# Moving the gate sort, two row scalings and the slot table in an attention and mixture-of-experts kernel

## What was changed

`sort_gates(0)` moves from the end of step 13 on TensorE to step 14, between its scores and its state products. On DVE the scaling of tiles 2 and 3 moves ahead of the low parts of tiles 0 and 1. `all_slots` moves from the end of the first slot into the second, ahead of its fifth block; the scaling of tiles 6 and 7 moves from the second slot's first two blocks to the end of the first slot, and that of tiles 8 to 11 up by two blocks each. The three matmuls on zeros ahead of the first slot are left out.

```diff
@@ DVE
+            gated_rows(2)
             sorted_lo(0)
+            gated_rows(3)
             sorted_lo(1)
-            gated_rows(2)
-            gated_rows(3)
             w_lo_part(0, 0, 0)
             sorted_lo(2)
             sorted_lo(3)
@@ DVE, slot
                 for j in range(J1):
-                    if index == 1 and j < NTB:
-                        gated_rows(NTB + j)
+                    if index == 1 and j < NTB - 2:
+                        gated_rows(NTB + 2 + j)
+                    if index == 1 and j == NTB - 2:
+                        all_slots()
@@ DVE, slot
                     if index == 0 and j == 7:
-                        all_slots()
                         sorted_gates(1)
+                        gated_rows(NTB)
+                        gated_rows(NTB + 1)
                     if index == 1 and 1 <= j <= NTB:
                         sorted_lo(NTB + j - 1)
@@ TensorE, attention steps
                     if t == 10:
                         logit_transposes(0)
+                    if t == 14:
+                        sort_gates(0)
                     state_products(t)
@@ TensorE, attention steps
                 if t == 12:
                     sort_ids(0)
-                if t == 13:
-                    sort_gates(0)
                 if t == NH - 1:
@@ TensorE, ahead of the slots
-            keep_warm(3, BO)
             pe.wait_ge(s_xl, 4)
             slot(0, SLOT, 0)
```

## The computation

```python
# decayed linear attention in blocks of 64 (2 batches, 8 heads, head size 64)
intra = (q_b @ k_b.T * Dmask) @ v_b
out_b = intra + (q_b * lam_pow) @ kv_state
kv_state = lam_block * kv_state + (k_b * rev_pow).T @ v_b
# top-1 mixture of 8 experts, hidden size 1024
logits = x @ w_gate + modality_bias[modality_id]
e = argmax(logits); gate = softmax(logits)[e]
out = gate * (relu(x @ w1[e]) @ w2[e])
# dense layer, hidden size 2048
h = x @ w_in
out = (h * clip(h + 3, 0, 6) / 6) @ w_out
```

## Baseline

| | before |
|---|---|
| median of 3 runs | 488.22 us (487.96 to 488.43) |
| profiled execution, its own time | 488.99 us |
| span of its trace | 487.2 us |
| PE (TensorE matmul) busy | 473.2 us, 97% |
| DVE busy | 251.1 us, 52% |
| ACT busy | 204.9 us, 42% |
| POOL busy | 51.7 us, 11% |
| granted clock of TensorE, mean | 0.999 |
| expert weights, 512 KB, median from issue to landing | 4.3 us |

### Its profile

How to read it: one execution, slowest core, us unless ns; L and a number is a source line. 1 busy time by engine, 2 the same in 40 slices (tenths; PEclk the granted TensorE clock), 3 DMA queues, 4 the chain that set the end, 5 groups by cost and what they waited for, 6 DMA issues and landing times.

```text
span 487.2 us, 7865 instructions
## 1 busy us (share of the span) xinstructions
PE 473.2 (97%) x2927; PEld 407.6 (84%) x2928; DVE 251.1 (52%) x442; ACT 204.9 (42%) x340; POOL 51.7 (11%) x66
## 2 busy tenths in 40 slices
PE   7999989999999999999999999999999999999994
PEld 4877779998999999998888888888888888888883
DVE  6459777768455344545444444544444545444441
ACT  7445464434444433434344444434434544333431
POOL 2543620060000000000000001100000030000003
PEclk9999999999999999999999999999999999999999
DMA  7999899266224243242222233432222243300002
GB/s 230 309 326 300 263 265 321 89 194 194 87 90 170 86 147 113 97 162 87 87 86 87 86 111 120 175 114 87 87 86 88 86 172 120 125 16 1 1 0 86
DMA packets 46405, 65.22 MB, mean 134 GB/s; under 512 B 2721, under 2 KB 30498, under 8 KB 46370
## 3 DMA queue, kind: packets, MB, share of 16 engines
q1 hardware_dynamic: 37906, 54.92, 33.8%
q0 software_dynamic: 1920, 6.29, 3.9%
q10 hardware_dynamic: 6544, 3.54, 2.4%
HBM read 58.06 MB, written 6.29 MB: 132 GB/s over the span
## 4 chain that ended last, share of the span: by engine, by line
PE 84%; DVE 3%; POOL 1%; issue 1%; ACT 1%; ACTq 0%; POOLq 0%; DVEq 0%
PE ps L1133 14%; PE ps L1165 14%; PE ps L1167 14%; PE ps L1135 14%; PE ps L1134 13%; PE ps L1166 13%; PE ps L1101 1%; DVE w_lo L862 0%; DVE x_lo L869 0%; PE ps L1093 0%; PE ps L1000 0%; PE ps L1031 0%; DVE x_lo L876 0%; POOL rows L430 0%; PE ps L1027 0%
## 5 line engine op out<-in xcount | busy, mean ns | idle before, releaser
L862 DVE TENSOR_TENSOR w_lo<-w_raw,w_hi 128x1024 fp32r<-128x1024 f32 x80 | 94.5, 1222 | 63.6 <-ACT w_hi L526 63.5
L1133 PE MATMUL ps<-x_hi,w_hi 128*128 128x512 f32 (+2 forms) x320 | 120.4, 376 | 0.0
L1135 PE MATMUL ps<-x_hi,w_lo 128*128 128x512 f32 (+2 forms) x320 | 119.2, 372 | 0.0
L1134 PE MATMUL ps<-x_lo,w_hi 128*128 128x512 f32 (+2 forms) x320 | 118.7, 371 | 0.0
L526 ACT ACTIVATE w_hi<-w_raw 128x1024 fp32r<-128x1024 f32 x80 | 80.5, 1052 | 51.4 <-PE ps L1167 50.9
L955 DVE SCALAR_TENSOR_TENSOR stage<-stage,ps 128x512 f32<-128x512 f32 x48 | 33.0, 687 | 101.2 <-ACT stage L619 100.2
L619 ACT ACTIVATE stage<-ps,half 128x512 f32<-128x512 f32 x48 | 33.1, 689 | 117.6 <-PE ps L1135 117.6
L1165 PE MATMUL ps<-w_hi,h_hi 128*128 128x512 f32 x192 | 75.9, 395 | 0.0
L1167 PE MATMUL ps<-w_hi,h_lo 128*128 128x512 f32 x192 | 75.4, 393 | 0.0
L1166 PE MATMUL ps<-w_lo,h_hi 128*128 128x512 f32 x192 | 74.7, 389 | 0.0
L1135 PEld LDWEIGHTS ps<-x_hi,w_lo 128*128 128x128 f32 x320 | 60.0, 188 | 8.3
(11 more groups left out here) (141 smaller groups left out, 446.9 us busy)
## 6 DMA issues: line engine op xcount, KB each, us to landing
w_raw<-in_moe_w SPq DMA_DIRECT2D x32, 512.0 KB, 4.3
w_raw<-in_moe_w_in SPq DMA_DIRECT2D x24, 512.0 KB, 3.4
w_raw<-in_moe_w_out SPq DMA_DIRECT2D x24, 512.0 KB, 4.8
qk_in<-in_qk SPq DMA_DIRECT2D x16, 384.0 KB, 5.2
kv_in<-in_kv SPq DMA_DIRECT2D x15, 384.0 KB, 5.5
x_scratch<-stage ACTq DMA_DIRECT2D x16, 192.0 KB, 5.0
kv_in<-in_kv ACTq DMA_DIRECT2D x1, 384.0 KB, 3.9
mask<-powers SPq DMA_DIRECT2D x6, 64.0 KB, 5.0
```

The lines of the kernel that those rows point to most:

```text
L862: dve.tensor_tensor(w_lo[p % 2][:, part, :], w_raw[p % 4][:, part, :], w_hi[p % 2][:, part, :].bitcast(F32), ALU.subtract).then_inc(s_wlo, 1)
L1133: pe.matmul(bank_out, sh_, mh_, start=(z == 0), stop=False)
L1134: pe.matmul(bank_out, sh_, ml_, start=False, stop=False)
L1135: ins = pe.matmul(bank_out, sl_, mh_, start=False, stop=(z == len(pairs) - 1))
```

## On the chip

New time over old: 0.9925, so faster.

The kernel after takes 484.94 us (median of 6 runs, 484.66 to 485.39) where the kernel before takes 488.33 us beside it (6 runs, 487.96 to 489.69). The ratio is 0.9925, with a 95% interval of 0.9909 to 0.9941: faster, by 3.4 us of medians.

A forecast was written before the change was run, and what follows sets the result against it. The prediction took the kernel as bounded almost everywhere by TensorE, 97% busy, so time could come only from its few gaps; 0.9 + 0.5 + 0.6 + 1.2 = 3.2 us, forecast 485.2 us, range 484.2 to 486.9.

The forecast's parts named there:

- gate sort behind step 14's scores: First gap, the POOL's gate parts: step 14's scores (0.94 us) run meanwhile, gaining some 0.9 of the 1.1 us.
- tiles 2 and 3 scaled ahead: Second gap, tile 2's transposes: they wait for the first low part instead, tile 3's for the second; about 0.5 of 1.07 us gained.
- no zero matmuls: Directly ahead of the first slot: three zero matmuls, 0.81 us with overlap, fall away, some 0.6 us net.
- table out of the way: Third gap, tile 6's transposes: with the slot table gone from the DVE's line there, the 1.2 us go.
- That the zeros were needed to hold the clock: Rival for leaving out the zeros alone: they hold the granted clock up before the first slot; no gain, 488.3 us or more.
- The table's new place: Second slot, about 127 us: 4.35 us mostly fit idle time; third slot's weights some 3 us late, TensorE's need about 1 later.
- The strongest way to the other side: Second slot: no slack, ScalarE sits behind late weights, TensorE waits some 3 to 4 us, gain eaten: 488.5 us.

## Looking back

### Why the prediction was right

**The main cause.** The kernel is 3.4 us faster (484.94 against 488.33 us, ratio 0.9925) because TensorE, busy 97% of the span, lost waits at three places and three zero matmuls at a fourth. Counted from the first gather of sorted rows on GpSimd, which lies ahead of all that was changed, the trace after ends 3.16 us earlier. The largest part is the slot table, 1.55 us: moved alone it took the kernel to 486.52 us against 488.42 (ratio 0.9962, 0.9948 to 0.9975). VectorE does its work in one line; the table stood there for 4.35 us, from 106.35 to 110.70 us, between the first slot's last weight split and three pieces that TensorE needs early in the second slot. These pieces are the results' low part, the scaling of tile 6 and the first block's low part. DVE in the trace before, 86 to 142 us, then PE, 104 to 116 us:

```profile
110.81 2.02 DVE L869 TENSOR_TENSOR x_lo<-ps,x_hi 128x400 fp32r<-128x400 f32 x4
112.74 0.48 DVE L780 TENSOR_SCALAR rows<-rows,gate_sorted 128x512 f32<-128x512 f32 x1
113.13 0.57 DVE L898 SCALAR_TENSOR_TENSOR h_lo<-ps,h_hi 128x400 fp32r<-128x400 f32 x1
```

```profile
113.27 0.65 PE L1101 MATMUL ps<-cst,rows 128*128 128x128 f32 x4 [1.19 <-DVE rows L780]
```

**The forecast.** It was 485.2 us, from a sum of four terms, 0.9 + 0.5 + 0.6 + 1.2 = 3.2 us; 488.22 less 3.2 is 485.0, and for the other 0.2 it gave no reason. The mechanisms were right. That the sum came within 0.1 us of the trace's 3.16 is in part luck: the last term was 0.35 us too small, and a loss of about 0.3 us was left out.

| term (us) | forecast | each part moved alone, in its trace | the same, ratio of times |
|---|---|---|---|
| gate sort behind step 14's scores | 0.9 | 0.87 | 0.9971 (0.9959 to 0.9984) |
| tiles 2 and 3 scaled ahead | 0.5 | 0.43 | 0.9994 (0.9976 to 1.0011) |
| no zero matmuls | 0.6 | 0.59 | 1.0006 (0.9990 to 1.0022) |
| table out of the way | 1.2 | 1.55 | 0.9962 (0.9948 to 0.9975) |

**The gate sort** went as forecast: the scores of step 14 fill the wait of 1.11 us for the POOL's gate parts, and the gain of 0.87 us was kept to the end (487.35 us against 488.42).

**The two small parts at the first slot** are shown by the traces alone: tiles 2 and 3 scaled ahead of the low parts, and no zero matmuls. The times of each don't tell it from nothing; with the zeros alone left out the kernel took 488.65 us against 488.42, and the gain of 0.59 us that its trace shows is just beyond the lower end of the interval (0.9990, or 0.5 us). What the zeros cost in time stays open.

That the zeros were needed to hold the clock is not borne out by the trace: without them the granted clock is 1.00 (2.4 GHz) in the first microseconds of the slot. The Trainium skill ("TensorE: Matmul & The Clock Gate", Part 1) says that TensorE falls to 1.2 GHz when it idles and rises again with work. The trace after agrees at its end: TensorE's last matmul starts at 476.50 us, and the granted clock is 0.50 from 480.4 us on. The pause ahead of the slot, with transposes and small matmuls in it, did not bring the clock down in that trace. It isn't shown for every execution: without the zeros alone the mean granted clock was 0.992 in two of twelve, below all 35 of the kernel before (0.995 to 0.999), while the kernel after, without them too, had 0.996 to 0.999 in six.

**The table's term was mis-sized,** 1.2 us for 1.55. The forecast took the listed wait for the rows of tile 6, 1.19 us. Two things were left out. The listed idle time begins at the modelled end of the last matmul, 0.34 us behind its start, while matmuls follow each other every 0.18 us, so some 0.16 us of the gap is counted as busy. And behind the transposes the next product waited a little more, for the first block's low part: it began 0.58 us after them before (113.27 to 113.85) and 0.36 us after (109.33 to 109.69). That the table and not the order behind it makes the gap is shown by moving the scaling of tiles 6 and 7 alone: the transposes then waited no longer, but the next product waited 2.11 us for that low part, and the kernel took 490.27 us against 488.42.

**What the sum left out on the other side** is about 0.3 us. The four parts alone add up to 0.87 + 0.43 + 0.59 + 1.55 = 3.44 us; together they give 3.16. At the first slot nothing is missing: alone they are worth 0.85 + 0.45 + 0.64 = 1.94 us there, and the trace after has 1.94. The second slot starts only 1.62 us early (its second matmul 52.79 us behind the first gather, before 54.41). The third block of the first slot waits in between: behind the transposes of tile 5 the next product begins 0.67 us after their start (72.19 to 72.86), before 0.35 (75.09 to 75.44). It needs the first block's low part, which DVE ends at 72.72 us and which stands in its line behind two weight splits. DVE in the trace after, 67 to 80 us, then PE, 71 to 78 us:

```profile
69.69 2.54 DVE L862 TENSOR_TENSOR w_lo<-w_raw,w_hi 128x1024 fp32r<-128x1024 f32 x2 [0.45 <-ACT w_hi L526]
72.15 0.57 DVE L900 SCALAR_TENSOR_TENSOR h_lo<-ps,h_hi 128x400 fp32r<-128x400 f32 x1
```

```profile
72.86 0.42 PE L1136 MATMUL ps<-x_hi,w_hi 128*128 128x400 f32 x1
```

These splits start 17.3 us behind the first gather, before 18.5: 1.2 us earlier, while TensorE is 1.94 us earlier. The second of them was late too, behind ScalarE, which stood 0.25 us idle until its weights landed. With the table one block later, a kernel that is the same up to there, that wait for the weights didn't occur: the product began 0.50 us after the transposes (71.80 to 72.30), and the matmul behind tile 6 came 3.36 us early instead of 3.17. So the size of the loss differs between executions, and part of it goes with the landing of the weights. What holds the rest is not shown, and no run separates it.

In that stretch the DMA engines are full: in the trace after they move 346 GB/s at a busy share of 1.03 from 67.2 to 75 us. Weights issued from 50 to 75 us take 8.2 us (median) from issue to landing, those from 150 to 300 us, at a share of about 0.3, 3.4 to 4.9 us. The Trainium skill ("DMA: Bandwidth & Descriptors", Issuing engines are not separate DMA queues) says that transfers issued from the scalar, sync or gpsimd engine run on the same 16 DMA engines and interleave. From 50 to 75 us the gathers (POOL), the stored rows (ACT) and the weights (SP) come from these three, and the longer time to landing agrees.

**The table's new place** was judged rightly. The forecast was that the third slot's weights would land some 3 us after ScalarE wants them, and that TensorE would need the consequence about 1 us later still. ScalarE waited 2.81 us. The low part behind it (of the seventh block) ended at 135.92 us and the products that need it began at 137.92: 2.0 us of room, not 1. The nearest room is that of the low part right behind the table, 127.93 us for a product at 128.75: 0.8 us. PE in the trace after, 128.5 to 142 us:

```profile
128.75 0.42 PE L1136 MATMUL ps<-x_hi,w_hi 128*128 x1
...
137.92 0.34 PE L1168 MATMUL ps<-h_hi,w_hi 128*128 128x400 f32 x1
```

The strongest way to the other side, a stall of 3 to 4 us there, didn't come. With the table one block later it began: ScalarE waited 5.30 us, TensorE 0.47 us, and the kernel took 485.49 us against 488.19 (ratio 0.9939, 0.9915 to 0.9963, which the times don't tell from the kernel after). My own expectation for that kernel, 488.2 us, was too high, since I took the table to move by 5.4 us and it moved by 2.4.

### What to carry to other kernels

An engine that is half idle can still hold up the busiest one: look for work in its in-order line that nobody needs soon, ahead of work that is needed now, and move the former to where the line has idle time and its readers have room. Here, reordering behind such a block only changed which piece was waited for. Gains need not add up where a later piece of work, here weight splits on two other engines, doesn't come earlier by as much. The room that a late piece has can be measured by moving it one step further and watching which wait appears.

### What was not expected

Starts counted from a fixed piece of work agree between executions to a hundredth or two of a microsecond, in traces of five kernels that leave that stretch alone (scores of the last attention step 6.73 to 6.74 us behind the first gather), while the first gather itself moved by 1.5 us from execution to execution (51.89 to 53.38). Differences of half a microsecond that the times don't resolve can therefore be read from one profile each, if a common piece ahead of the change is taken as zero. What is read holds for that one execution. Two kernels that are the same up to there reached the matmul behind tile 6 at 57.55 and 57.36 us behind the first gather, behind a stretch with full DMA engines. And moving the scaling of tiles 6 and 7 alone cost 0.80 us in its trace, but 1.0 to 2.2 us by its twelve times.

The idle time listed before the transposes of tile 6 in the trace before, 1.19 us, was some 0.15 us too small: the last matmul ahead of them began at 111.75 us and they at 113.27, 1.52 us apart, where 0.18 us is the usual spacing. The modelled duration of a matmul, 0.34 us, hides the difference.
